# Attention, mixture of experts and SwiGLU on one core: activations and weights split in pairs, relu and plan in one VectorE operation, new orders of work

### Which function is being tuned?

```python
# attention (4 batches, 8 heads, 576 positions, 64 each; local and strided masks) gives x: 2304 x 512
P = exp(x @ w_gate - max)                       # the plan: 2304 tokens x 8 experts
for _ in range(8):
    P /= P.sum(1, keepdims=True) + 1e-09
    P /= P.sum(0, keepdims=True) + 1e-09
    P *= N / E
for e in range(8):                              # w1[e]: 512 x 1024, w2[e]: 1024 x 512
    h = np.maximum(x @ w1[e], 0.0)
    out += P[:, e:e + 1] * (h @ w2[e])
rms = np.sqrt(np.mean(out * out, axis=-1, keepdims=True) + 1e-06)
xn = out / rms * rms_g
g = xn @ w_gate2                                # 512 x 1536
return (g * sigmoid(g) * (xn @ w_val)) @ w_out  # everything fp32
```

### What was edited?

The hidden activations lie in pairs (T3 with T1, T2 with T4, B21 with B22), so that one ScalarE copy and one VectorE subtraction split two blocks; B11 stays alone. The up weights are split in three operations and not seven, the down weights of both units together in six and not fourteen, the blocks for the last layer in one and not seven. Relu and plan are one VectorE operation. Down weights are loaded ahead into a staging place of their own, and one of their sums moves to the step before. The orders of ScalarE, GpSimd and VectorE change with that.

```diff
-        def scale(s, o):                                    # GpSimd
-            v = h_part(hs_raw, s, o)
-            if expert_of(s) == 0:
...
-                pool.wait_ge(relu_done, 3 * (s - 4 * TP) + {O_B11: 1, O_B22: 2, O_B21: 3}[o])
-                ins = nc.gpsimd.tensor_tensor(v, v, plan_at(s, 0 if o != O_B22 else 1), ALU.mult)
-            ins.then_inc(h_summed, 1)
...
-        def relu(s, o):                                     # ScalarE
-            if expert_of(s):
-                act.wait_ge(added, 3 * s + {O_B11: 1, O_B22: 2, O_B21: 3}[o])
-                v = h_part(hs_raw, s, o)
-                nc.scalar.activation(v, v, ACT.Relu).then_inc(relu_done, 1)
...
+        def scale(s, o):                                    # VectorE
+            v = hidden(s, o)[2]
+            dve.wait_ge(added, 3 * s + SCALE_COUNT[o])
+            if expert_of(s) == 0:
+                ins = nc.vector.tensor_scalar(v, v, 0.0, None, ALU.max)
+            else:
+                dve.wait_ge(plan_loaded[s // 2 % 2], 16 * ((s // 2 - 2 * TP) // 2 + 1))
+                ins = nc.vector.scalar_tensor_tensor(v, v, 0.0, plan_at(s, 0 if o != O_B22 else 1), ALU.max, ALU.mult)
+            ins.then_inc(scaled, 1)
...
+        def high(s, n):                                     # ScalarE, a pair at a time
+            if n in (0, 3):
+                act.wait_ge(scaled, 3 * s + SCALE_COUNT[O_B21 if n else O_B11])
+            else:
+                act.wait_ge(h_summed, 4 * s + SUM_COUNT[(None, O_T3, O_T4)[n]])
+            hi, _, src = hidden_of(s, (O_B11, O_T3, O_T2, O_B21)[n])
+            nc.scalar.activation(hi, src, ACT.Copy).then_inc(h_hi_done[n], 1)
...
+        def low(s, n):                                      # VectorE, a pair at a time
...
+            hi, lo, src = hidden_of(s, (O_B11, O_T3, O_T2, O_B21)[n])
+            nc.vector.tensor_tensor(lo, src, hi.bitcast(fp32), ALU.subtract).then_inc(h_ready[n], 1)
...
         def moe_step(s):                                    # GpSimd
             if s:
                 h_sum(s - 1, O_T2)
-                scale(s - 1, O_B21)
                 h_sum(s - 1, O_T4)
-            scale(s, O_B11)
...
+            if place == 1:
+                if hf == 0:
+                    wd_sum(hf, O_S3)
+                wd_sum(hf, O_S1)
+                wd_sum(hf, O_S2)
             if place == 2:
-                for j in range(2):
-                    wd_sum(hf, j, O_S4)
-            scale(s, O_B22)
-            if place == 1:
-                for j in range(2):
-                    for o in (O_S1, O_S3, O_S2):
-                        wd_sum(hf, j, o)
+                wd_sum(hf, O_S4)
...
+            if place == 0 and s:
+                wd_sum(hf, O_S3)
...
         def moe_step(s):                                    # ScalarE
-            if s:
-                relu(s - 1, O_B21)
-                high(s - 1, O_T1)
-                high(s - 1, O_T3)
             snap(s, 0)
             if s:
-                high(s - 1, O_T2)
-                high(s - 1, O_B21)
+                high(s - 1, 2)
             snap(s, 1)
-            relu(s, O_B11)
+            high(s, 0)
             if s:
-                high(s - 1, O_T4)
-            high(s, O_B11)
+                high(s - 1, 3)
...
             snap(s, 2)
-            relu(s, O_B22)
-            high(s, O_B22)
...
+            high(s, 1)
...
         def moe_step(s):                                    # VectorE
-            if s:
-                low(s - 1, O_T3)
             if even and d >= 1:
                 gather(d - 1, O_A12)
             if s:
-                low(s - 1, O_T1)
-                low(s - 1, O_B22)
+                low(s - 1, 1)
             add(s, 0)
+            if d >= 0 and not even:
+                gather(d, O_A22)
+            scale(s, O_B11)
             if s:
-                low(s - 1, O_T2)
-                low(s - 1, O_B21)
-                low(s - 1, O_T4)
+                low(s - 1, 2)
...
+            scale(s, O_B22)
             if d >= 0 and even:
                 gather(d, O_S3)
             keep_c12(s)
-            if d >= 0 and not even:
-                gather(d, O_S4)
-            weights(s, 1)
             small_work(s, 3)
+            if d >= 0:
+                gather(d, O_S2 if even else O_S4)
...
             add(s, 2)
-            low(s, O_B11)
-            if s % ROUND == 1:
-                wd_low(half_of_step(s), O_A11)
-                wd_low(half_of_step(s), O_S3)
+            scale(s, O_B21)
+            low(s, 0)
+            weights(s, 1)
```

More of the change, by code:

```diff
@@ L82 @@
 DN_BEGINS = (O_A11, O_S3, O_A12)
[L85 to L91, removed]
+SUM_COUNT = {O_T1: 1, O_T3: 2, O_T2: 3, O_T4: 4}
+SCALE_COUNT = {O_B11: 1, O_B22: 2, O_B21: 3}
+PARTS = 4
+PART_OF = {O_B11: 0, O_T3: 1, O_T1: 1, O_T2: 2, O_T4: 2, O_B21: 3, O_B22: 3}
+H_PLACES = [O_B11, O_B21, O_B22, O_T3, O_T1, O_T2, O_T4]
+WD_SPLITS = 6
+WD_COUNT = {O_A11: 1, O_S3: 2, O_A22: 3, O_S2: 4, O_S1: 5, O_S4: 5, O_A12: 6}
+WD_SUMS = {O_S3: 1, O_S1: 2, O_S2: 3, O_S4: 4}
 SPLIT_FIRST = 3
@@ L214, in build, with h_places @@
     assert SPARE + 2 * H_SLOT <= H_HI and (NPROD + 1) * H_SLOT <= 2 * h_bytes
[L215 to L219, removed]
+    def h_places(name, dtype):
+        return [{o: at(f"{name}{k}_{o}", [P, 1 if o == O_B11 else 2, 2, T], dtype, h_at[k][o])
+                 for o in (O_B11, O_T3, O_T2, O_B21) if o in h_at[k]} for k in range(4)]
+    h_split, h_raw = h_places("h_split", f32r), h_places("h_raw", fp32)
     plan_t = at("plan_t", [P, 2, P], fp32, REST2 + 2 * H_SLOT)
     plan_b = at("plan_b", [P, 2, XW], fp32, X_HI2)
-    plan_first = at("plan_first", [P, XW], fp32, X_HI2 + 2 * XW * 4)
+    plan_first = at("plan_first", [P, XW], fp32, X_HI2 + 4 * XW * 4)
     HALF = X_HI2 + 2 * XW * 4
+    stage = [at("stage0", [P, 2, 3, WW], fp32, ACC + acc_bytes // TP), at("stage1", [P, 2, 3, WW], fp32, HALF)]
+    assert HALF + 6 * WW * 4 <= X_HI2 + 4 * XW * 4
     half_hi = at("half_hi", [P, NPROD, P], f32r, HALF)
@@ L337, in build @@
     w1_loaded = [sem("w1_loaded0"), sem("w1_loaded1")]
-    wd_loaded = {o: sem(f"wd_loaded{o}") for o in (O_A11, O_A12, O_S3, O_A22)}
+    wd_loaded = sem("wd_loaded")
+    a12_loaded = sem("a12_loaded")
     x_loaded = [sem(f"x_loaded{o}") for o in range(NPROD)]
@@ L402, in build @@
     c12_done = sem("c12_done")
-    relu_done = sem("relu_done")
+    scaled = sem("scaled")
     h_summed = sem("h_summed")
-    h_hi_done = sem("h_hi_done")
-    h_ready = sem("h_ready")
+    h_hi_done = [sem(f"h_hi_done{n}") for n in range(PARTS)]
+    h_ready = [sem(f"h_ready{n}") for n in range(PARTS)]
     dn_done = sem("dn_done")
@@ L536, in load_w1, with load_stage, load_a12 @@
                 .then_inc(w1_loaded[u % 2], 16)
-        def load_wd(hf, o):
-            row, col = {O_A11: (0, 0), O_S3: (0, 1), O_A12: (1, 0), O_A22: (1, 1)}[o]
+        def load_stage(hf):
             if hf:
-                sp.wait_ge(dn_done, NPROD * (TP * hf - 1) + DN_COUNT[o])
+                sp.wait_ge(wd_ready, WD_SPLITS * (hf - 1) + WD_COUNT[O_S2])
+            if hf > SPLIT_FIRST:
+                sp.wait_ge(half_kept, 32 * min(2 * (hf - SPLIT_FIRST), 2 * KC))
             for j in range(2):
-                src = stream[stream_row(2 * hf + j, 2 + row)]
-                sp.dma_start(wd_raw[j][:, o, :], src[:, col * WW:(col + 1) * WW]).then_inc(wd_loaded[o], 16)
+                sp.dma_start(stage[1 if hf else 0][:, j, 0:2, :],
+                             stream[stream_row(2 * hf + j, 2)].rearrange("p (h n) -> p h n", h=2))\
+                    .then_inc(wd_loaded, 16)
+                sp.dma_start(stage[1 if hf else 0][:, j, 2, :], stream[stream_row(2 * hf + j, 3)][:, WW:2 * WW])\
+                    .then_inc(wd_loaded, 16)
+        def load_a12(hf):
+            if hf:
+                sp.wait_ge(dn_done, NPROD * (TP * hf - 1) + DN_COUNT[O_A12])
+            for j in range(2):
+                sp.dma_start(wd_raw[:, j, O_A12, :], stream[stream_row(2 * hf + j, 3)][:, 0:WW])\
+                    .then_inc(a12_loaded, 16)
         def load_x(d, o):
@@ L623, in _ @@
                 keep_x_lo(n, o)
+        sp.wait_ge(values_done, 2 * MPAIRS)
+        load_stage(0)
         for s in range(MOE):
@@ L646, in _ @@
                     sp.wait_ge(x_kept[1], 16 * 2 * NPROD)
-                    for o in (O_A11, O_S3, O_A22, O_A12):
-                        load_wd(0, o)
+                    load_a12(0)
                     sp.wait_ge(x_kept[0], 16 * 2 * NPROD)
@@ L653, in _ @@
                     sp.wait_ge(x_kept[TP - 1], 16 * NPROD)
+                if place == 5 and hf + 1 < HALVES:
+                    load_stage(hf + 1)
                 for o in range(NPROD):
@@ L957, in w1_high, with w1_highs, half_high @@
             nc.scalar.activation(w1_hi[u % 2][:, o, :], w1_raw[u % 2][:, o, :], ACT.Copy).then_inc(w1_hi_done, 1)
-        def wd_high(hf, o):
-            for j in range(2):
-                if o in wd_loaded and o != O_S3:
```

(99 more changed lines are left out.)

162 lines of the change are left out of this document (80 added, 82 removed).

### What does the profiler show before the change?

How to read it: one execution, slowest core, us unless ns; L and a number is a source line. 1 busy time by engine, 2 the same in 40 slices (tenths; PEclk the granted TensorE clock), 3 DMA queues, 4 the chain that set the end, 5 groups by cost and what they waited for, 6 DMA issues and landing times.

```text
span 2348.9 us, 34064 instructions
## 1 busy us (share of the span) xinstructions
PE 2079.3 (89%) x11451; PEld 1978.3 (84%) x11451; DVE 1752.1 (75%) x2750; ACT 982.8 (42%) x2314; POOL 1112.5 (47%) x1126
## 2 busy tenths in 40 slices
PE   9988887988888888888888888888888889999999
PEld 7888786988888888888888888888888878989998
DVE  6667877777777787777777777778777677677666
ACT  5543333444444444444444444444444433334332
POOL 2965466655555655555555655555655431020000
PEclk9999998989999999999999999999999899999999
DMA  6765364656665756657475666575755244554453
GB/s 201 255 257 181 129 218 148 202 182 217 201 209 184 239 161 233 196 189 247 153 240 181 213 203 210 187 234 162 236 191 191 95 144 148 184 198 179 180 208 133
DMA packets 253053, 453.20 MB, mean 193 GB/s; under 512 B 19808, under 2 KB 138192, under 8 KB 252880
## 3 DMA queue, kind: packets, MB, share of 16 engines
q1 hardware_dynamic: 252880, 451.02, 57.5%
HBM read 407.62 MB, written 43.33 MB: 192 GB/s over the span
## 4 chain that ended last, share of the span: by engine, by line
PE 45%; DVE 25%; POOL 13%; issue 10%; ACT 7%; DVEq 0%; POOLq 0%; DMA 0%; SPq 0%; ACTq 0%
PE ps L1680 15%; PE ps L1681 14%; PE ps L1682 13%; DVE acct L1303 4%; DVE hs_lo L1339 4%; DVE w_lo L1221 4%; DVE hs_raw L1312 3%; ACT hs_hi L1011 3%; DVE half_lo L1236 3%; DVE wd_lo L1231 3%; POOL w_raw L758 2%; POOL hs_raw L803 2%; POOL wd_raw L772 2%; POOL hs_raw L793 2%; ACT hs_raw L1007 2%
## 5 line engine op out<-in xcount | busy, mean ns | idle before, releaser
L1680 PE MATMUL ps<-x_hi,w_hi 128*128 128x384 f32 x1344 | 472.8, 352 | 122.5 <-ACT hs_raw L995 122.5
L1680 PE MATMUL ps<-hs_hi,wd_hi 128*128 128x384 f32 x1344 | 477.4, 355 | 113.2 <-issue 54.2
L1339 DVE TENSOR_TENSOR hs_lo<-hs_raw,hs_hi 128x384 fp32r<-128x384 f32 x672 | 478.4, 741 | 132.6 <-ACT hs_hi L1011 78.9
L793 POOL TENSOR_TENSOR hs_raw<-hs_raw,plan_b 128x384 f32<-128x384 f32 x252 | 263.6, 1046 | 644.7 <-ACT hs_raw L1007 615.1
L1681 PE MATMUL ps<-hs_lo,wd_hi 128*128 128x384 f32 x1344 | 469.1, 349 | 0.0
L1682 PE MATMUL ps<-hs_hi,wd_lo 128*128 128x384 f32 x1344 | 469.1, 349 | 0.0
L1011 ACT ACTIVATE hs_hi<-hs_raw 128x384 fp32r<-128x384 f32 x672 | 334.0, 517 | 313.9 <-POOL hs_raw L793 181.0
L1682 PE MATMUL ps<-x_hi,w_lo 128*128 128x384 f32 x1344 | 464.8, 346 | 0.0
L1681 PE MATMUL ps<-x_lo,w_hi 128*128 128x384 f32 x1344 | 463.9, 345 | 0.0
L803 POOL TENSOR_TENSOR hs_raw<-hs_raw,hs_raw 128x384 f32<-128x384 f32 x384 | 430.4, 1141 | 34.6 <-DVE hs_raw L1330 14.6
L1680 PEld LDWEIGHTS ps<-x_hi,w_hi 128*128 128x128 f32 x1344 | 266.4, 198 | 144.5 <-ACT hs_raw L995 144.2
(11 more groups left out here) (158 smaller groups left out, 2930.7 us busy)
## 6 DMA issues: line engine op xcount, KB each, us to landing
x_hi<-kept_xh SPq DMA_DIRECT2D x329, 384.0 KB, 3.7
x_lo<-kept_xl SPq DMA_DIRECT2D x329, 384.0 KB, 5.0
w_raw<-stream SPq DMA_DIRECT2D x64, 256.0 KB, 6.0
wd_raw<-stream SPq DMA_DIRECT2D x128, 128.0 KB, 3.9
plan_b<-kept_plan SPq DMA_DIRECT2D x42, 384.0 KB, 7.1
wb_hi<-kept_hi SPq DMA_DIRECT2D x18, 896.0 KB, 4.6
wb_lo<-kept_lo SPq DMA_DIRECT2D x18, 896.0 KB, 6.4
wa_hi<-kept_hi SPq DMA_DIRECT2D x17, 896.0 KB, 4.6
```

The costliest lines, as they stand in the source:

```text
L793: ins = nc.gpsimd.tensor_tensor(v, v, plan_at(s, 0 if o != O_B22 else 1), ALU.mult)
L1339: nc.vector.tensor_tensor(h_part(hs_lo, s, o), h_part(hs_raw, s, o), h_part(hs_hi, s, o).bitcast(fp32), ALU.subtract).then_inc(h_ready, 1)
L1680: nc.tensor.matmul(out_ap, a_hi, b_hi, start=first, stop=False, **free)
```

### How long did it take before?

| | |
|---|---|
| median of 3 runs | 2349.69 us (2348.05 to 2351.07) |
| profiled execution | 2350.74 us, span 2348.9 us |
| TensorE matmul busy | 2079.3 us (89%), 11451 matmuls |
| VectorE busy | 1752.1 us (75%) |
| GpSimd busy | 1112.5 us (47%) |
| ScalarE busy | 982.8 us (42%) |
| mean granted clock | 0.952 |

### What happened to the run time?

New time over old: 0.9498, so faster.

The kernel after takes 2232.28 us (median of 3 runs, 2229.65 to 2232.99) against 2349.69 us before: a ratio of 0.9498, 95% interval 0.9476 to 0.9519. The profiled execution has a span of 2230.7 us.

The account below looks back on a forecast made before the run. TensorE should set the pace in the MoE rounds but is held up, a round taking 108.6 us where 86 would do. The sum was 2350 - 85 - 45 = 2220 us, range 2125 to 2315.

Parts of the forecast that it names:

- First term: Once-a-round stall at the down-weight sums: 6.3 us a round, 101 us in all, of which 85 us expected to go.
- the reason given: The change sums both units in one operation, moves one sum a step earlier and loads into a staging place beforehand.
- The prediction's chain: Once a round: GpSimd's down-weight sums from 1253.5 us, an activation difference, VectorE's split of it, TensorE starting only at 1262.4.
- Second term: Products wait for the ScalarE snapshot behind relus and splits, 56.1 us in 760; half is 60 us, 45 counted.
- VectorE's account: VectorE pays 10 us a round (0.56 us an operation), saves about 15 by pairs and merged splits; net slightly lighter.
- The clock: After the once-a-round stall, 19 matmuls run at 0.32 us; 19 x 0.15 us counted within the 6.3 us a round.
- The strongest way to the other side: VectorE's longer operations delay its adds: product waits grow 2 us a round, first loss stays, about 2380 us; slower 0.10.

### Why the prediction came out right, and which steps did not

The forecast was 2220 us in a range of 2125 to 2315, and 2232.3 was measured. The direction and the main place, stalls of TensorE in the rounds of the mixture of experts with time at the lower clock behind them, were right. Not all terms were.

**The main cause.** VectorE works off one ordered queue, and before the change it had too much standing ahead of what TensorE needs. In the kernel after it is the merged splits that carry the gain: with every split single again and all else of the change kept, the kernel took 2328.8 us, 96.5 us more than with the change. With relu and product back on ScalarE and GpSimd and the weight splits back in their old place, but merged, it took 2242.3 us; with the splits single as well, 2345.0 us, as before. With the pairs of hidden blocks alone made single it took 2282.5 us, so they hold about half of it. These figures were all taken with the new early loads of the down weights in place, which cost time themselves (below). The kernel with every split single, though it has relu and plan on VectorE, is 67.9 us slower than the kernel before with that one move (2260.9 us); what merging is worth without the loss by the loads is open.

**Three mends that overlap.** In the kernel before, six weight splits (4.56 us) stood ahead of VectorE's last add of a third step, the relu that needs the add headed ScalarE's queue, and the snapshot stood behind it. Three mends, each by itself on the kernel before, gave nearly the same: relu and plan on VectorE 2260.9 us, the weight splits moved behind the add 2260.5 us, merged up-weight and last-layer splits 2267.6 us. The first two took the waits on the snapshot from 122.5 us to 9.0 and 11.5, so they do pay for the same waits. The third left 93.9 us of them; it shortened several waits a little, and half of its gain was time at the lower clock. All together, with the rest of the change, gave 2232.3. Part of what is missing from the sum of the three is overlap, and 56 us of it is a loss that the change brings in.

**First term: 85 us from the down weights being summed together, earlier and from a staging place.** The stall did go: TensorE's idle time that the profile puts down to issue, that is to nothing it can see, fell from 54.4 to 7.4 us, and the third step of a round, where it stood, from 21.0 to 15.0 us. The step that failed is the reason given. With only relu and plan moved to VectorE and the down weights handled as before, it already fell to 20.1 us. GpSimd had idled 4.61 us for a relu ahead of the sums; that this wait, and not the products that also left GpSimd, made the sums late was not tested apart. With the early down weights kept and the merging, the move of relu and plan and the new place of the weight splits taken out, it was 19.4 us, and the time was still 2345.0: either change shortens this stall, and the early sums didn't pay in that kernel, since the first step of a round grew from 16.7 to 18.8 us and the fifth from 16.3 to 18.6. The prediction's chain also stopped too early. Its last link was the split of the activation difference, which ended at 1260.0 us; TensorE started at 1262.4, just behind the second of the four down-weight splits that VectorE did next (the second ended at 1262.3):

```profile
1259.94 3.83 DVE L1231 TENSOR_TENSOR wd_lo<-wd_raw,wd_hi 128x256 fp32r<-128x256 f32 x4
```

**Second term: 45 us from half of the waits on the snapshot.** The mechanism, a snapshot behind a relu in ScalarE's ordered queue, was right; the size was not. Half of those waits over 16 rounds is 64 us by the prediction's own rows, not 60, and the waits fell by 86.1 us, from 122.5 to 36.4. In the kernel after, more than half of the fall doesn't need these moves: with relu and product put back the waits were 42.8 us, and with the weight splits back in their old place as well 71.3. Most of the 36.4 us left came with the loads of the next round's down weights; with these issued later it was 9.6 us.

**VectorE's account: slightly lighter.** It missed. Relu and plan cost 14.0 us a round (224 / 16) where 10 were counted, with a mean of 0.80 us for an operation and not 0.56. The 0.56 was read from the one operation of this kind with its input in PSUM; with both large inputs in SBUF it takes 0.56 us too when GpSimd is idle, and up to 1.69 us beside it. The splits saved 12.1 us a round (193 / 16) where 15 were counted. That 0.57 us for 128 columns against 0.73 for 384 shows a large fixed part was a misreading: half of the splits of 128 columns took 0.28 us or less, and the mean is lifted by those beside GpSimd. VectorE's busy time rose from 1752.1 to 1770.3 us.

**What was not foreseen: 56 us given back.** The four loads that bring the next round's down weights to the staging place wait for a store to land, at the head of SyncE's queue, and hold the x and up-weight loads behind them. With the same loads issued after the others the kernel took 2176.0 us and not 2232.3; the first step of a round took 17.6 us in the mean and not 21.9. That the forecast came near the measured time is in part luck: the second term was counted too small, and this loss was not counted at all.

**The clock.** It was priced into the first term only, at 19 matmuls at the lower clock (the chain shows 18), 2.9 us a round or 46 us. Over the whole span TensorE's busy time fell by 41.3 us for the same matmuls, 35% of the gain. The size was near. In the third step, the one priced, matmuls at the slower pace of 0.32 us fell from 245 to 28 over fifteen rounds; the second step, which was not priced, fell from 188 to 79, and the first, with the loads' loss, rose from 36 to 83.

The strongest way to the other side, product waits growing by longer VectorE operations, did not come out as a loss: waits on accumulator adds grew (12.9 to 54.8 us), but less than the snapshot waits fell.

### What carries over to other kernels?

When engines with fixed orders wait for one another, look for the bulky work that stands ahead of the one small result the next engine needs; moving one line behind that result gave 88 us here, as much as moving three operations a step to another engine. Don't add the gains of changes that cut the same chain: each gave 80 to 88 us alone, and two of them together only 10 us on top of the third and the rest. A mean duration can hide two populations: look at the shortest, the median and the longest before taking a fixed cost from it. Before a load is put at the head of a shared queue, look at what its wait will hold up behind it.

### What did the runs show of the hardware?

- A VectorE operation with two large inputs in SBUF takes longer beside a working GpSimd; with one input in PSUM it doesn't. Relu and plan on 384 columns with both in SBUF (kernel after), the same with one in PSUM (kernel before), and the hidden splits (kernel before; ns shortest/median/longest, first and last start, forms):

```profile
L1365 DVE SCALAR_TENSOR_TENSOR h_raw<-h_raw,plan_b x252: 541/559/1691, 343.5 to 1764.8; 128x384 f32<-128x384 f32 x126
L1330 DVE SCALAR_TENSOR_TENSOR hs_raw<-ps,plan_b x84: 545/558/558, 353.5 to 1879.1; 128x384 f32<-128x384 f32 x84
L1339 DVE TENSOR_TENSOR hs_lo<-hs_raw,hs_hi x672: 535/546/1381, 130.3 to 1891.1; 128x384 fp32r<-128x384 f32 x168
```

  Of the 252 in the first line, 141 have no GpSimd operation beside them, and none of these took over 0.56 us; the mean of the other 111 is 1.12 us. Of the 84 in the second line, 68 have GpSimd at work beside them, and the longest took 0.56 us. The Trainium skill, "GPSIMD Engine Reference", section "Specifications", says that GpSimd's SBUF interfaces are shared with VectorE and contend where VectorE has two SBUF inputs; the trace agrees, with these figures.
- Two scalings of the kernel after, 5.5 us apart in VectorE's timeline. GpSimd was at work until 1189.9 us and idle from 1191.7 to 1195.2:

```profile
1188.91 1.40 DVE L1365 SCALAR_TENSOR_TENSOR h_raw<-h_raw,plan_b 128x384 f32<-128x384 f32 x1
...
1194.44 0.56 DVE L1365 SCALAR_TENSOR_TENSOR h_raw<-h_raw,plan_b 128x384 f32<-128x384 f32 x1
```

- Less idle time of TensorE can come with a higher granted clock, but needn't. With merged up-weight and last-layer splits on the kernel before, its idle time fell by 43.1 us of span, its busy time by 43.5 us for the same 11451 matmuls, and the mean granted clock rose from 0.952 to 0.973. With the early down weights and new orders alone (2345.0 us) its idle time fell by 25.1 us and its busy time rose by 15.8 us, at 0.946.
